# Windowed attention and four experts in one kernel: two heads with whole q and k, biases kept on the chip, three buffers of q and k, a group split by k tiles, another order of later sums

### What does this kernel compute?

```python
# q, k, v: (4 batches, 8 heads, 576, 64); probs: (2304, 4); w1: (4, 512, 1024); w2: (4, 1024, 512)
scores = q @ k.T / sqrt(64)
scores = where((rel >= 0) & (rel < 128), scores + slope[h] * -abs(rel), -1e9)   # rel = query - key
attn = exp(scores - rowmax)
attn = attn / (sum(attn) + 1e-9)
x = (attn @ v).reshape(2304, 512)
p = probs / (probs.sum(-1) + 1e-9)
out = sum over e of p[:, e] * (relu(x @ w1[e]) @ w2[e])
```

### Which lines change?

The first two heads (RAW = 2) are not split: their scores are single float32 products of q and k as loaded, and only 64 of the 128 duplicated rows are loaded. q and k have three buffers instead of two, so the load of head n waits for the split of head n-3. The eight bias tables stay in SBUF for the whole attention; their store to DRAM and the 21 loads of 128 KB from step 9 on are gone. w_sums now shares its memory with the third buffer. The split of each group of x is made for each of the four k tiles by itself, in different steps: at steps 4, 6, 8 and 10 for the first group, where one block at step 10 did it before. Of the later experts, the transfers of w2 chunks are issued behind those of acc and x; quad_hi and the sums of a quad are made one place earlier, ahead of the additions of their step. The denominators' addition of 1e-9 is made by another instruction of VectorE.

```diff
+GROUP_STEPS = [[ALONE - 7 + 2 * k for k in range(KT)]]
+GROUP_STEPS += [[min(HEADS * r + 7 + k, STEPS - 2) for k in range(KT)] for r in range(1, BESIDE + 1)]
...
+RAW = 2
+QKBUFS = 3
...
-        w_sums = sb("w_sums", len(W_SUMS) * CHUNK)
+        place = ExitStack()
+        w_sums = sb("w_sums", len(W_SUMS) * CHUNK, stack=place)
+        place.close()
+        qk_raw = [sb("qk_raw2", 2 * SEQ)]
...
-        bias_all = sb("bias_all", HEADS * SPAN, stack=place)
...
-        bias = [sb(f"bias{i}", SPAN, stack=place) for i in range(2)]
+        bias = sb("bias", HEADS * SPAN, stack=place)
...
         def load_qk(eng, n):
-            need(eng, q_lo_done, n - 1)
-            need(eng, k_lo_done, n - 1)
-            eng.dma_start(qk_raw[n % 2][:, :], qk[n:n + 1, :, :].rearrange("a d s -> (a d) s")).then_inc(qk_in[n % 2], 16)
+            back = n - QKBUFS
+            if back >= RAW:
+                eng.wait_ge(q_lo_done, back + 1 - RAW)
+                eng.wait_ge(k_lo_done, back + 1 - RAW)
+            else:
+                need(eng, scores_ready[2], back + 1)
+            rows = DH if n < RAW else P
+            eng.dma_start(qk_raw[n % QKBUFS][0:rows, :], qk[n:n + 1, 0:rows, :].rearrange("a d s -> (a d) s"))\
+               .then_inc(qk_in[n % QKBUFS], 16)
...
@@ SP, start @@
-            load_qk(sp, 0)
-            load_qk(sp, 1)
+            for n in range(QKBUFS):
+                load_qk(sp, n)
+            sp.wait_ge(v_zeroed, 1 + VBUFS)
+            load_v(0)
             for c in range(STAGES):
                 load_chunk(c)
-            sp.wait_ge(v_zeroed, 1 + VBUFS)
-            load_v(0)
+            load_qk(sp, QKBUFS)
+            load_v(1)
             sp.dma_start(share[:, :], dp).then_inc(dp_in, 16)
-            load_qk(sp, 2)
-            load_qk(sp, 3)
-            load_v(1)
-            sp.wait_ge(bias_made, HEADS)
-            sp.dma_start(bias_dram, bias_all[:, :]).then_inc(bias_kept, 16)
-            sp.wait_ge(bias_kept, 16)
...
@@ SP, each step @@
-                if live(j + 2) and j + 2 >= AT_HOME:
-                    load_bias(j + 2)
...
@@ SP, later experts @@
+                for t in range(TILES):
+                    load_acc(s, t)
+                if s + 1 < LATER:
+                    load_x(s + 1, 0)
                 if g == 0:
                     for f in range(FT):
                         for c in tile_chunks(e, "w2", f):
                             load_chunk(c)
-                for t in range(TILES):
-                    load_acc(s, t)
-                if s + 1 < LATER:
-                    load_x(s + 1, 0)
...
@@ ACT, each step @@
-                if j >= ALONE - 1 and (j - ALONE + 1) % HEADS == 0 and j + 1 < STEPS:
-                    group_hi((j - ALONE + 1) // HEADS)
-                if j == STEPS - 4:
-                    group_hi(BESIDE)
+                for r, k in group_tiles(j):
+                    group_hi(r, k)
...
@@ ACT, later experts, each quad @@
+                    for of in new_quads(s)[q - 1:q] if q > 0 else ():
+                        quad_hi(e + 1, of)
                     keep_m(n, "22", c_bank, m_done[M5], m5_kept)
-                    for of in new_quads(s)[q - 2:q - 1] if q > 1 else ():
-                        quad_sums_hi(e + 1, of)
+                    for of in new_quads(s)[q - 1:q] if q > 0 else ():
+                        quad_sums_hi(e + 1, of, range(2))
+                    keep_m(n, "12", a_bank, m_done[M6], u2_kept)
                     block_hi(n, "11")
-                    keep_m(n, "12", a_bank, m_done[M6], u2_kept)
+                    for of in new_quads(s)[q - 1:q] if q > 0 else ():
+                        quad_sums_hi(e + 1, of, range(2, len(W_SUMS)))
                     block_hi(n, "12")
...
-                    for of in new_quads(s)[q - 1:q] if q > 0 else ():
-                        quad_hi(e + 1, of)
                 block_hi(n, "22")
                 block_hi(n, "21")
                 if s + 1 < LATER:
                     x_hi(s + 1, 0)
-                for of in new_quads(s)[QUADS - 2:QUADS - 1]:
-                    quad_sums_hi(e + 1, of)
...
@@ DVE, each step, ahead of add_bias(j + 1) @@
+                for r, k in group_tiles(j - 1):
+                    group_lo(r, k)
...
-                if j >= ALONE - 1 and (j - ALONE + 1) % HEADS == 0 and j + 1 < STEPS:
-                    group_lo((j - ALONE + 1) // HEADS)
...
@@ DVE, later experts, each quad @@
                     if q > 0:
                         block_lo(n - 1, "22")
                         block_lo(n - 1, "21")
+                        for of in new_quads(s)[q - 1:q]:
+                            quad_sums(e + 1, of)
                     add_m(n, "11", b_bank, m_done[M2], m1_kept)
...
-                    for of in new_quads(s)[q - 1:q] if q > 0 else ():
-                        quad_sums(e + 1, of)
...
@@ PE @@
             def scores(n, b):
-                pe.wait_ge(q_lo_done, n + 1)
-                pe.wait_ge(k_lo_done, n + 1)
+                if n < RAW:
+                    pe.wait_ge(qk_in[n % QKBUFS], (n // QKBUFS + 1) * 16)
+                else:
+                    pe.wait_ge(q_lo_done, n + 1 - RAW)
+                    pe.wait_ge(k_lo_done, n + 1 - RAW)
...
+                    if n < RAW:
+                        raw = qk_raw[n % QKBUFS]
+                        last = pe.matmul(out_s, raw[0:DH, q0:q0 + ROWS[u]], raw[0:DH, SEQ + k0:SEQ + k0 + keys],
+                                         start=True, stop=True)
+                        continue
...
             def hidden(f, r, ps):
                 for k in range(KT):
+                    if f == 0:
+                        pe.wait_ge(xg_lo_done, r * KT + k + 1)
```

More of the change, by code:

```diff
@@ L103 @@
 INV_SLOTS = 4
-AT_HOME = ALONE
 S2_ALONE = ALONE - 2
@@ L171, in attention_experts @@
         place = ExitStack()
-        qk_raw = [sb(f"qk_raw{i}", 2 * SEQ, stack=place) for i in range(2)]
+        qk_raw = [sb(f"qk_raw{i}", 2 * SEQ, stack=place) for i in range(2)] + qk_raw
         v_raw = [sb(f"v_raw{i}", VCOLS, stack=place) for i in range(VBUFS)]
@@ L198, in attention_experts @@
         acc_dram = nc.dram_tensor("acc_dram", (NTOK, DM), F32, kind="Internal").ap()
-        bias_dram = nc.dram_tensor("bias_dram", (P, HEADS * SPAN), F32, kind="Internal").ap()
         inv_dram = nc.dram_tensor("inv_dram", (INV_SLOTS, UNITS * P), F32, kind="Internal").ap()
@@ L218, in s_bank @@
             return bank[6] if b == 2 and n <= S2_ALONE else bank[b]
-        qk_in = [sem(f"qk_in{i}") for i in range(2)]
+        qk_in = [sem(f"qk_in{i}") for i in range(QKBUFS)]
         v_in = [sem(f"v_in{i}") for i in range(VBUFS)]
-        bias_in = [sem(f"bias_in{i}") for i in range(2)]
         inv_in = [sem(f"inv_in{i}") for i in range(2)]
@@ L227, in attention_experts @@
         bias_made = sem("bias_made")
-        bias_kept = sem("bias_kept")
         ident_made = sem("ident_made")
@@ L318, in tiled, with group_tiles @@
             return xg[:, :].rearrange("p (k c) -> p k c", k=KT)
+        def group_tiles(j):
+            return [(r, k) for r, steps in enumerate(GROUP_STEPS) for k in range(KT) if steps[k] == j]
         def heads_of(g):
@@ L381, in load_v @@
                              .rearrange("a p c -> (a p) c")).then_inc(v_in[n % VBUFS], 16)
[L383 to L387, removed]
             def load_chunk(c):
@@ L548, in q_low @@
             def q_low(n):
-                pool.wait_ge(k_lo_done, n)
+                need(pool, k_lo_done, n - RAW)
                 need(pool, v_lo_done, n - 3 - WHOLE)
@@ L553, in q_low @@
                     pool.wait_ge(stage_free[c % STAGES], c // STAGES + 1)
-                pool.wait_ge(q_hi_done, n + 1)
+                pool.wait_ge(q_hi_done, n + 1 - RAW)
                 lower = q_stack[n % 2][DH:P, :]
-                pool.tensor_tensor(lower, qk_raw[n % 2][DH:P, 0:SEQ], lower.bitcast(F32),
+                pool.tensor_tensor(lower, qk_raw[n % QKBUFS][DH:P, 0:SEQ], lower.bitcast(F32),
                                    ALU.subtract).then_inc(q_lo_done, 1)
             def k_low(n):
-                pool.wait_ge(k_hi_done, n + 1)
-                pool.wait_ge(q_lo_done, n + 1)
-                pool.tensor_tensor(k_lo[n % 2][:, :], qk_raw[n % 2][:, SEQ:2 * SEQ],
+                pool.wait_ge(k_hi_done, n + 1 - RAW)
+                pool.wait_ge(q_lo_done, n + 1 - RAW)
+                pool.tensor_tensor(k_lo[n % 2][:, :], qk_raw[n % QKBUFS][:, SEQ:2 * SEQ],
                                    k_hi[n % 2][:, :].bitcast(F32), ALU.subtract).then_inc(k_lo_done, 1)
@@ L594, in _ @@
             pool.wait_ge(ident_made, 2)
-            q_low(1)
-            k_low(1)
             for j in range(STEPS):
@@ L599, in _ @@
                     v_split(j - 2)
-                if live(j + 2):
+                if live(j + 2) and j + 2 >= RAW:
                     q_low(j + 2)
@@ L611, in make_q_hi, with group_hi @@
             def make_q_hi(n):
```

(57 more changed lines are left out.)

### What does the profiler show before the change?

The page is one execution under the profiler, slowest core; times in us unless marked ns, Lnnn a source line. Parts: engine busy times, 40 slices in busy tenths (PEclk is TensorE's granted clock), DMA queues, the critical chain, the costliest instruction groups (busy, mean ns, idle before and its releaser), DMA issues.

```text
span 944.2 us, 14757 instructions
## 1 busy us (share of the span) xinstructions
PE 902.7 (96%) x5239; PEld 816.6 (86%) x5239; DVE 538.9 (57%) x1262; ACT 381.9 (40%) x1005; POOL 223.5 (24%) x236
## 2 busy tenths in 40 slices
PE   4887999999999999999999999999999999999998
PEld 4776988988989998978989889889898898898996
DVE  6786687887734326672644846725448467264331
ACT  4676755655603313541413526414135264141320
POOL 4677865555304220000000620000007200000000
PEclk9898999999999999999999999999999999999999
DMA  6566555445131121344033233440332334403102
GB/s 211 162 207 222 158 142 178 128 139 167 45 102 65 60 71 53 97 138 134 1 112 112 68 124 95 139 135 1 111 112 65 126 94 141 134 1 112 57 23 78
DMA packets 61625, 101.88 MB, mean 108 GB/s; under 512 B 9169, under 2 KB 32497, under 8 KB 61425
## 3 DMA queue, kind: packets, MB, share of 16 engines
q1 hardware_dynamic: 57520, 84.42, 28.3%
q10 hardware_dynamic: 4032, 16.52, 5.6%
HBM read 76.19 MB, written 24.72 MB: 107 GB/s over the span
## 4 chain that ended last, share of the span: by engine, by line
PE 82%; DVE 5%; POOL 4%; DMA 4%; issue 2%; SPq 1%; ACT 1%; ACTq 0%; DVEq 0%; POOLq 0%
PE bank L1192 29%; PE bank L1174 22%; PE bank L1125 11%; PE bank L1134 10%; PE bank L1095 5%; PE bank L1109 3%; PE bank L1073 2%; DMA xs<-x_dram 2%; POOL wc_lo L592 1%; POOL q_stack L556 1%; POOL k_lo L562 1%; DMA stage<-w 1%; DVE hs_lo L841 1%; SPq L394 1%; DMA inv_bc<-inv_dram 1%
## 5 line engine op out<-in xcount | busy, mean ns | idle before, releaser
L1192 PE MATMUL bank<-w_hi,hs_hi 128*128 128x512 f32 x432 | 168.7, 391 | 6.3 <-DVE hs_lo L841 6.3
L1192 PE MATMUL bank<-w_hi,hs_lo 128*128 128x512 f32 x432 | 168.5, 390 | 0.0
L1174 PE MATMUL bank<-xc_hi,wc_lo 128*128 128x384 f32 x504 | 168.5, 334 | 0.0
L1174 PE MATMUL bank<-xc_lo,wc_hi 128*128 128x384 f32 x504 | 168.5, 334 | 0.0
L1174 PE MATMUL bank<-xc_hi,wc_hi 128*128 128x384 f32 x504 | 168.4, 334 | 0.0
L1192 PE MATMUL bank<-w_lo,hs_hi 128*128 128x512 f32 x432 | 168.4, 390 | 0.0
L659 ACT ACTIVATE snap<-bank 128x384 f32<-128x384 f32 x108 | 52.9, 490 | 193.3 <-PE bank L1174 193.2
L592 POOL TENSOR_TENSOR wc_lo<-stage,wc_hi 128x256 fp32r<-128x256 f32 x36 | 28.4, 815 | 406.1 <-DVE w_sums L798 406.1
L849 DVE SCALAR_TENSOR_TENSOR acc<-bank,share,acc 128x512 f32<-128x512 f32 x54 | 40.5, 749 | 135.7 <-PE bank L1192 135.7
L835 DVE TENSOR_TENSOR snap<-bank,snap 128x384 f32<-128x384 f32 x108 | 60.2, 558 | 75.4 <-PE bank L1174 75.4
L1192 PEld LDWEIGHTS bank<-w_hi,hs_hi 128*128 128x128 f32 x432 | 81.1, 188 | 24.9 <-DVE hs_lo L841 8.4
(11 more groups left out here) (98 smaller groups left out, 1698.7 us busy)
## 6 DMA issues: line engine op xcount, KB each, us to landing
stage<-w SPq DMA_DIRECT2D x128, 128.0 KB, 2.6
qk_raw<-qk ACTq DMA_DIRECT2D x28, 576.0 KB, 4.0
acc_dram<-acc SPq DMA_DIRECT2D x54, 256.0 KB, 2.0
acc<-acc_dram SPq DMA_DIRECT2D x54, 256.0 KB, 2.9
xs<-x_dram SPq DMA_DIRECT2D x16, 768.0 KB, 5.1
inv_bc<-inv_dram SPq DMA_DIRECT2D x32, 144.0 KB, 3.0
x_dram<-x SPq DMA_DIRECT2D x4, 1152.0 KB, 6.9
out<-acc SPq DMA_DIRECT2D x18, 256.0 KB, 2.0
```

Source lines behind the costliest of these rows:

```text
L1174: last = pe.matmul(ps[:, 0:GROUP], wt[:, w], xt[:, at], start=first and k == 0 and m == 0, stop=k == HALF_K - 1 and m == 2, skip_group_che ...
L1192: last = pe.matmul(y_later[t % 2][:, :], ht[:, h], wt[:, f * DM:(f + 1) * DM], start=at == 0 and m == 0, stop=at == FT - 1 and m == 2)
```

### How long did it take before?

| what | value |
|---|---|
| median of 3 runs | 943.56 us (943.09 to 948.68) |
| the profiled execution: time, span | 946.05 us, 944.2 us |
| busy: PE, DVE, ACT, POOL | 902.7, 538.9, 381.9, 223.5 us |
| granted TensorE clock, mean | 0.991 of full speed |
| PE busy in 0 to 80 us | 54.4 us |
| PE busy in 80 to 260 us | 173.7 us |
| PE busy in 260 to 944.2 us | 674.7 us |

### Did it help?

The kernel now needs 0.89% less time.

| | before | after |
|---|---|---|
| median of 9 runs each, on the same chip | 944.09 us | 935.19 us (933.69 to 939.48) |
| ratio, with 95% interval | | 0.9911 (0.9892 to 0.9930) |
| profiled execution: time, span | 946.05, 944.2 us | 934.03, 932.2 us |
| mean granted TensorE clock, profiled execution | 0.991 | 0.998 |
| first piece of expert 0 begins | 87.5 us | 78.2 us |

The kernel became 0.89% faster, 8.9 us by the medians. The two profiled executions lie 12.0 us apart, more than the medians, because the one of before is above its own median. In them the whole difference stands at 277.16 against 265.31 us, where expert 0 begins to run alone: 11.85 us. The long part behind that point gives 0.2 us.

A forecast was written before the change was run, and what follows sets the result against it. The prediction took TensorE to bound the kernel nearly everywhere, leaving about 41.5 us of idle time to win. Its terms, 2.4 + 3 + 4 + 4, about 13 us, gave 930.5 us, range 924 to 938.

The forecast's parts named there:

- What bounds the kernel: Whole kernel: TensorE busy 902.7 of 944.2 us, so about 41.5 us of idle time is all that reordering can win.
- the stall near 76 us: TensorE's 6.0 us wait behind one block copy and subtraction; by k tiles a quarter falls there, 4 us gained.
- The start: whole heads save 2.4 us: At the start, TensorE's 7.2 us wait for head 0's split becomes a wait for q and k, near 4.8 us.
- GpSimd's splits of q and k: Early heads: whole head 1 and the third buffer save half of TensorE's 6.0 us of waits for GpSimd, 3 us.
- The later experts: loading x first and making the weight sums earlier: At the ends of the experts' stretches: 6.3 us of waits on hs_lo shrink, saving 4 us.
- the slower case that the prediction named: Later experts: weight sums wait for GpSimd's splits, 3.09 us at each of six quads, 18.5 us; time 949 us.
- The biases' transfers bound nothing: Bias store and loads through DRAM: claimed to bound nothing, with no gain counted for them.
- the two terms that worked: Heads' part: GpSimd's splits of q and k, 3 us, and the block split of x near 76 us, 4 us.
- the other two: The start with whole heads, 2.4 us, and the later experts' new order, 4 us.

### Why was the prediction nearly right?

The main cause of the gain is in the heads' part, and it is two of the change's parts: a third buffer of q and k, and the split of each group of x by k tiles. With these two alone, on the kernel before, the ratio is 0.9913 (0.9881 to 0.9946); the whole change has 0.9911 (0.9892 to 0.9930). Taking back the third buffer alone costs 3.5 us (ratio 0.9948), taking back the k tiles alone 5.1 us (0.9965), each uncertain by some 2.5 us; together 8.6 of the measured 8.9 us. The kernel with the two parts also had the new order of the loads at the start and the other instruction for the addition of 1e-9, which were not tried apart.

The forecast was 930.5 us, 13 us of gain; the measured time is 935.19 us, 8.9 us of gain, inside the range of 924 to 938. Faster by over 1% was called likeliest, and 0.89% is just short of it.

- *What bounds the kernel: TensorE nearly everywhere, so only its idle time can be won.* Right in the main: TensorE's share of the span rose from 96% to 97%. But it is not idle time alone that can be won: products that run at the lower clock count as busy, and part of the gain was there (the stall near 76 us, below).
- *The start: whole heads save 2.4 us.* Too much. TensorE began at 4.55 us instead of 7.18, 2.6 us earlier, but the assumption was wrong that a whole head's float32 products cost what its split ones did: those of both heads ran from 4.55 to 12.81 us, some 4.1 us a head, where the split ones of head 0 had taken 2.4 us (7.18 to 9.54). So the products of the first two heads ended no earlier than before (12.81 us, 12.70 before). The first transposes did come 1.3 us earlier (16.44 us instead of 17.78), but by way of head 2: ScalarE, which had the scores of head 0 earlier, rounded head 2 at 10.26 us instead of 11.71, GpSimd split it sooner, and TensorE waited 1.47 us for that instead of 2.92. Splitting these heads again changed the time by 1.6 us, inside the interval.
- *GpSimd's splits of q and k: 3 us, since the third buffer lets loads start sooner and frees ScalarE.* Right in mechanism, and in size within the noise: 3.5 us when the third buffer was taken back, and TensorE's waits for these splits, 6.0 us before and 1.5 after, were 6.4 us again. The wait behind them was ScalarE's: 19.5 us between 20 and 88 us before the change, and 19.1 us again with two buffers, spent behind a load of q and k that waited for the split of the same step. ScalarE then rounded the next head late, and GpSimd split it late, a loop of the two engines through one buffer. With three the load waits for a split that was made one step earlier.
- *The stall near 76 us behind the block split of x: 4 us.* Right in cause, and near in size partly by luck: with the block put back alone the kernel took 5.1 us more, but only 1.7 us of it is at that place in the traces, and the prediction had counted the length of one wait. With the block TensorE's wait there, 3.5 us instead of 2.1, ended no later (74.50 against 75.17 us); the transposes and products behind it took 5.5 us instead of 3.1, at a granted clock of 0.70 instead of 1.00 in the ten microseconds from 70. The rest arises by the two later places where a group of x is split, and most of that is the clock as well: with the block, TensorE's 27 products behind a wait of 1.8 us took 3.02 us at a granted clock of 0.83, without it 1.73 us at 1.00 behind a wait of 1.5 us.
- *The later experts: loading x first and making the weight sums earlier saves 4 us.* This is the term that failed most. The wait for hs_lo, the rest of an expert's hidden layer, did fall from 6.3 to 1.1 us (it stands half way through a stretch, ahead of the second layer, and not at its end as the prediction had it), but the nine stretches of the later experts went from 567.96 to 567.78 us, and putting the old order back changed the time by 1.5 us, inside the interval. Over all traces the stretches sum to 567.5 us in the mean with the new order and 568.7 with the old, so about 1 us may be there, and 4 us are not seen. The wait was exchanged for others. In an expert's first stretch the w2 chunks, now behind the loads of acc, reach ScalarE late (one wait of 3.1 us in the fourth of the nine), and TensorE stands 1.3 us for snap, ScalarE's copy of a result out of its bank. In an expert's last stretch, VectorE and ScalarE wait for the next expert's weights (VectorE 2.0 us on the chunk and 1.3 us on GpSimd's split, ScalarE 2.8 us on chunks) ahead of the additions that TensorE needs; that stretch grew by 0.9 us for the first expert change. In part this is the slower case that the prediction named, the weight sums waiting for GpSimd ahead of those additions, at a small part of its 18.5 us. Which of the two, the chunks or the sums, costs more time was not tried apart.
- *The biases' transfers bound nothing.* Right: with the store and the loads put back the ratio was 0.9907 (0.9879 to 0.9935).

The sum came near since its errors were of both signs: the two terms that worked were forecast at 3 + 4 = 7 us and measured 8.6, while the other two, 6.4 us together, brought nothing that stands clear of the noise. That the time fell inside the range is partly luck.

### What carries over to other kernels?

Follow an engine that is not the bottleneck: if it issues a load whose wait is on another engine's work of the same step, everything behind that load in its program inherits the wait, and one more buffer can take the wait away, though here no engine was listed as waiting for the load itself in that part (20 to 88 us). Split a block that sits on one step when its parts can be made in the steps before, and price a stall with the slower products that may follow it as well as its length. Before counting a wait as gain, ask which work is moved ahead of which: here the wait on hs_lo was exchanged for waits on weights moved into the same in-order programs, and the stretch as a whole, from its start to its end, is what shows it.

### What did the hardware show that was not expected?

**A VectorE copy stretches beside GpSimd.** The copy that makes k_hi takes 0.46 us alone and up to 1.59 us when GpSimd is subtracting. Two steps of the kernel after, first VectorE's copies, then GpSimd's instructions around the second (timeline: start us, us, engine, line, operation):

```profile
55.37 0.46 DVE L876 CAST k_hi<-qk_raw 128x576 fp32r<-128x576 f32 x1
...
66.32 1.59 DVE L876 CAST k_hi<-qk_raw 128x576 fp32r<-128x576 f32 x1
```

```profile
66.18 1.41 POOL L558 TENSOR_TENSOR q_stack<-qk_raw,q_stack 64x576 fp32r<-64x576 f32 x1 [0.44 <-ACT q_stack L614]
67.98 1.41 POOL L564 TENSOR_TENSOR k_lo<-qk_raw,k_hi 128x576 fp32r<-128x576 f32 x1 [0.40 <-DVE k_hi L876]
```

The second copy began 0.14 us after GpSimd's subtraction and ended 0.32 us after it (67.91 against 67.59 us), as if it had stood until GpSimd was done. The Trainium skill's page "SBUF — State Buffer", in its section "SBUF: two separate sides", states that VectorE and GpSimd share a pair of ports which, when VectorE's operation uses both pairs or reads two SBUF inputs, the one to start first holds for its whole instruction, and it names a float32 copy from SBUF to SBUF as such an operation; the trace agrees, with 1.59 us beside 0.46. Busy time of VectorE in such a step is therefore, by this reading, partly waiting for GpSimd, and k_lo, which needs the copy, then waits for it in turn (0.40 us).

**The clock's part in a stall.** In the kernel before, TensorE stood 6.04 us up to 82.16 us; in the ten microseconds from 80 its granted clock was 0.66, and nine transposes took 2.13 us and the head's 27 products 3.02 us:

```profile
82.16 2.13 PE bank L1109 x9
84.29 3.02 PE bank L1095 x27
```

Behind the wait of 2.12 us in the kernel after, at a granted clock of 1.00, the transposes took 1.21 us and the products 1.72. The clock has two levels, 1.2 and 2.4 GHz: 0.66 is a stretch that has both. Over 17 runs on one chip the kernel before had a mean granted clock between 0.987 and 0.996, and over 9 runs the kernel after between 0.994 and 0.998; with the block split of x put back alone it was 0.989 to 0.996. So part of the gain is likely products that ran at the higher level; no run took the clock apart from the waits.
